# A routing step done batch by batch on VectorE, in a Fourier mixer with two expert layers

## The chip, the cores and the metric

One core of a Trainium2 chip runs the whole program. The metric is the time of one execution on the device in microseconds (us); lower is better. TensorE multiplies matrices, VectorE and ScalarE work elementwise, GpSimd and SyncE issue transfers here.

## The reference

Three steps follow one another on 4 x 2496 tokens of 256 numbers, all in fp32.

```
Y  = soft_threshold(complex_linear(rfft(x, axis=1)), 0.01);  x = irfft(Y)      # mixing over the sequence
logits = x @ w_gate + modality_bias[modality_id]                               # (9984, 8)
e_idx  = argmax(logits);  gate = 1 / (sum(exp(logits - max)) + 1e-9)
out[e_idx == e] = gate * (relu(x @ w1[e]) @ w2[e])                             # first expert layer
# second expert layer: a token goes to its best expert that has room (1248 each),
# the pairs taken in falling order of x @ w_gate2; then relu(x @ w1[e]) @ w2[e]
```

The change touches how `e_idx`, `gate` and the order of the tokens by expert are worked out for the first expert layer.

## The kernel before

**The mixing stage** (about the first 326 us) treats the four batches in units of two frequency slots, ten units to a batch, 40 in all. In each unit `u` TensorE transforms unit `u + 1` (`dft64_unit`, line 999), mixes unit `u` (`mix_unit`, L1014), transforms back unit `u - 1` (L1024), and then does steps of two neighbouring stages: first-stage pairs of the next batch (L988) and third-stage steps of the batch before (`third_step`). VectorE does in the same order `spectrum_low(u + 1)` (L1500 to L1505), `threshold(u)` (L1512 to L1520), its share of the first copies, and `third_copy(t)`. ScalarE does `spectrum_high`, the copy of the inverse transform, first copies and its part of `third_copy`. Every engine runs its own list strictly in order; semaphores join them.

**The third stage** has 44 steps `t` (`PAIRS`), 11 per batch (`PB`), each for two columns of 117 tokens. Step `t` transforms pair `t` back (L1038), transposes pair `t - 1` (L1059) and computes the logits of pair `t - 2` (L1052). VectorE adds the bias table to them and writes them to `lg` (L1556). `lg` holds 117 partitions x 88 columns x 8 experts, so 22 columns belong to a batch (`JB`). Batches 0 and 1 have their last logits at steps 12 and 23, in units 24 and 34; the third stage of the rest runs after the last unit, in a tail in which TensorE also transposes the second weights (L1075), VectorE copies them (L1585) and TensorE multiplies the copies with the second gate (L1086), in halves set by the hand-written `W2_HALVES`.

**The routing** starts when all logits are there. On VectorE, with each instruction linked to the next by a semaphore (`link`): maximum, difference, choice as a one-hot `oh` (L1590 to L1597), a scan that ranks tokens within an expert, counts per partition (L1604), sum of the exponentials (ScalarE, L1354) and its reciprocal (L1608). TensorE adds the counts over the partitions (L1120, L1121). VectorE turns the totals into tile bases and each token's place in the sorted list (L1611 to L1624), works out the expert of each of the 46 tiles (`tile_e`, L1634 to L1638), clears the list (L1640), casts an iota table for one-hots (`iotac`, L1641), and makes the operands of the list in four chunks (L1649 to L1654). TensorE multiplies these, 88 matmuls (L1126). The sum, copied on VectorE (L1657), is the list of rows by tile; with it GpSimd gathers the first tile's tokens and the tiles start. SyncE loads each tile's `w2` and ScalarE rounds `w1` (L1361) as soon as `tile_e` is known; ScalarE rounds `w2` at L1377.

Tensors are carved by hand out of three regions of the on-chip memory and reuse each other's place; the routing's tiles lay in `region_c` over the transform tables of the mixing stage, which are dead by then.

**The expert layers** then run to the end, about 1325 us, TensorE nearly always busy.

Of the kernel before, what the change touches and what calls it, by code (L numbers as in the profile page):

```python
# [19 lines left out]
I32 = mybir.dt.int32  # L20
F32R = mybir.dt.float32r
BF16 = mybir.dt.bfloat16
ALU = mybir.AluOpType
# [50 lines left out]
NEG = -1.6e38  # L74
W2_HALVES = (1, 1, 1, 4, 1, 1, 1, 1, 1, 1, 1, 1, 1, 1, 0, 0, 0)
# [116 lines left out]
def build(nc, A, out):  # L192
# [10 lines left out]
    with ctx:  # L203
# [93 lines left out]
        zeros = carve(region_b, b0, 870)  # L297
        b0 += 870
# [13 lines left out]
        b0 += GC * E  # L312
        b_vin = b0 = max(b0, E * KD * F + 2880)
# [13 lines left out]
        mx = rc(GC)  # L327
        dd = rc(GC * E).rearrange("p (j e) -> p j e", e=E)
        ex = rc(GC * E).rearrange("p (j e) -> p j e", e=E)
        wq = rc(GC * E).rearrange("p (j e) -> p j e", e=E)  # L330
        cm = rc(GC)
        oh = rc(GC * E).rearrange("p (e j) -> p e j", e=E)
        onesw = rc(GC * E)
        sc = rc(GC * E).rearrange("p (e j) -> p e j", e=E)
        sprev = rc(E)
        rcnt = rc(E)
        tots = rc(E)
        cmpt = rc(E * T1)
# [3 lines left out]
        gsum = rc(GC)  # L342
# [10 lines left out]
        LB = NT * LC // 2  # L353
        c0 = max(c0, 5 * LB)
        gbuf = rc(GC)
# [362 lines left out]
        def _(sp):  # L718
# [140 lines left out]
            sp.wait_ge(s_gb, 1)  # L859
# [118 lines left out]
        def _(pe):  # L978
# [139 lines left out]
            pe.wait_ge(s_cnt, 1)  # L1118
# [178 lines left out]
        def _(act):  # L1297
# [55 lines left out]
            act.wait_ge(s_d, 1)  # L1353
            act.activation(ex[0:TP, :, :], dd[0:TP, :, :], ACT.Exp).then_inc(s_exp, 1)  # L1354
# [130 lines left out]
        def _(v):  # L1485
# [54 lines left out]

            def third_copy(t):
# [24 lines left out]
            for u in range(UN):  # L1566
                if u + 1 < UN:
                    spectrum_low(u + 1)
                threshold(u)
                for p in first_pairs(u):  # L1570
                    if p % 2 == 0:
                        first_copy(p)
                if u == QN - 1:
                    bias_table()
                for t in third_steps(u):
                    third_copy(t)
            for n, t in enumerate(third_steps(UN)):
                third_copy(t)
                for half in w2_halves(n):
# [3 lines left out]
                    if half:  # L1583
# [3 lines left out]
            v.wait_ge(s_lg, PAIRS)  # L1587

            T = slice(0, TP)
            link(v.tensor_reduce(mx[T], lg[T], AX.X, ALU.max))  # L1590
            v.tensor_tensor(dd[T], lg[T], mx[T].unsqueeze(2).to_broadcast([TP, GC, E]), ALU.subtract).then_inc(s_d, 1)
            v.wait_ge(s_d, 1)
            link(v.tensor_scalar(wq[T], dd[T], 0.0, None, ALU.is_equal))
            link(v.tensor_tensor(wq[T], wq[T], rank8[T].unsqueeze(1).to_broadcast([TP, GC, E]), ALU.mult))
            link(v.tensor_reduce(cm[T], wq[T], AX.X, ALU.max))
            link(v.tensor_tensor(cm[T], cm[T], ok[T], ALU.mult))
            link(v.tensor_tensor(oh[T].rearrange("p e j -> p j e"), rank8[T].unsqueeze(1).to_broadcast([TP, GC, E]),  # L1597
                                 cm[T].unsqueeze(2).to_broadcast([TP, GC, E]), ALU.is_equal))
            link(v.memset(onesw[:, :], 1.0))
            link(v.tensor_tensor_scan(sc[T].rearrange("p e j -> p (e j)"), onesw[T], oh[T].rearrange("p e j -> p (e j)"),  # L1600
                                      0.0, ALU.mult, ALU.add))
            link(v.memset(sprev[:, 0:1], 0.0))
            link(v.tensor_copy(sprev[T, 1:E], sc[T, 0:E - 1, GC - 1]))
            v.tensor_tensor(rcnt[T], sc[T, :, GC - 1], sprev[T], ALU.subtract).then_inc(s_cnt, 1)  # L1604
            v.wait_ge(s_exp, 1)
            link(v.tensor_reduce(gsum[T], ex[T], AX.X, ALU.add))
            link(v.tensor_scalar(gsum[T], gsum[T], 1e-9, None, ALU.add))
            v.reciprocal(gbuf[T], gsum[T]).then_inc(s_gb, 1)  # L1608
# [24 lines left out]
            ct = cmpt[:, 0:E * T1].rearrange("p (t e) -> p t e", e=E)  # L1633
            link(v.tensor_scalar(cinc, cinc, float(TR), None, ALU.mult))  # L1634
            link(v.tensor_tensor(ct, cinc.unsqueeze(1).to_broadcast([P, T1, E]),
                                 tile0[:, :].unsqueeze(2).to_broadcast([P, T1, E]), ALU.is_le))
            link(v.tensor_reduce(val[:, 0:T1], ct, AX.X, ALU.add))
            v.tensor_scalar(tile_e[:, :], val[:, 0:T1], float(E - 1), None, ALU.min).then_inc(s_te, 1)  # L1638

            v.memset(list1[:, :], 0.0)  # L1640
            link(v.tensor_copy(iotac, iota128[:, :].unsqueeze(2).to_broadcast([P, P, LP])))  # L1641
            for g in range(LCH):
# [3 lines left out]
                if g >= 1:  # L1646
# [8 lines left out]
                                iotac[T, :, 0:LC], ALU.is_equal).then_inc(s_o1, 1)  # L1655
            v.wait_ge(s_l1, LCH)
# [200 lines left out]
```

## Time and profile before

| | |
|---|---|
| median of 3 runs | 1828.13 us (1821.31 to 1828.85) |
| the profiled execution | 1824.66 us, span 1822.7 us |
| TensorE busy | 1628.5 us, 89% |
| VectorE busy | 1152.2 us, 63% |
| ScalarE busy | 679.4 us, 37% |
| stretch 431 to 497 us, TensorE / VectorE busy | 31.16 / 42.49 us of 66, granted clock 0.50 |
| stretch 182 to 364 us, TensorE / VectorE busy | 178.05 / 74.92 us of 182, granted clock 0.94 |

The profile is of one execution; the span runs from its first instruction to its last, and its time is a little more. A granted clock of 1 is TensorE's 2.4 GHz, 0.5 is 1.2 GHz. All times in the rows are from the start of the span.

### The profile page before, as it was taken

The page shows a single profiled execution, that of the slowest core. Times are in us where ns is not written, and L with a number is a line of the kernel's source. Part 1 is how long each engine was busy: PE and PEld are TensorE (multiplying, and loading weights), DVE is VectorE, ACT ScalarE, POOL GpSimd, SP SyncE. Part 2 cuts the span into 40 slices and gives each one's busy share as a digit, 9 for nine tenths or more (in the row PEclk, how much of TensorE's full clock was granted, in tenths as well). Part 3 has the DMA queues.
Part 4 walks back from the last instruction along what each step waited for, and adds up shares of the span by engine and source line. Part 5 has one row for each costly group of instructions (what it writes and reads, how often), then busy time and mean ns, then how long its engine had stood idle before and what let it go on. Part 6 is the DMA issues. An engine that isn't in the chain of part 4 may idle for free.

```text
span 1822.7 us, 36229 instructions
## 1 busy us (share of the span) xinstructions
PE 1628.5 (89%) x13004; PEld 1490.6 (82%) x13004; DVE 1152.2 (63%) x2361; ACT 679.4 (37%) x1322; POOL 482.3 (26%) x441
## 2 busy tenths in 40 slices
PE   2999999994799999999999933898989899989898
PEld 1788889883399999999999923797979787879798
DVE  1464445225576766766677657869696969696951
ACT  0223333121066666666666600323232322222231
POOL 1111111100143444434444202031314140405042
PEclk7899999775599999999999955999998999899999
DMA  7667654645044444444444402020202021111110
GB/s 230 197 183 230 214 177 125 190 138 185 16 131 124 131 139 132 134 122 133 139 132 135 111 6 66 10 82 24 84 22 87 30 82 52 56 53 56 49 58 29
DMA packets 117290, 195.55 MB, mean 107 GB/s; under 512 B 16014, under 2 KB 94479, under 8 KB 113143
## 3 DMA queue, kind: packets, MB, share of 16 engines
q1 hardware_dynamic: 96134, 142.36, 24.5%
q0 software_dynamic: 21056, 51.80, 10.5%
q8 instruction: 70, 1.15, 0.3%
q14 instruction: 30, 0.24, 0.0%
HBM read 139.93 MB, written 54.19 MB: 107 GB/s over the span
## 4 chain that ended last, share of the span: by engine, by line
PE 76%; DVE 18%; DMA 3%; issue 2%; SPq 1%; ACT 0%; POOLq 0%; POOL 0%; DVEq 0%
PE ps L1170 15%; PE ps L1151 15%; PE ps L1246 10%; PE ps L1014 6%; PE ps L1232 5%; DVE region_b L598 5%; PE ps L1189 3%; PE ps L1209 3%; PE ps L1038 2%; PE ps L988 2%; PE ps L1086 2%; PE ps L1024 2%; PE ps L999 2%; PE ps L1126 2%; PE ps L1059 2%
## 5 line engine op out<-in xcount | busy, mean ns | idle before, releaser
L957 POOL DMA_INDIRECT region_b<-rows_after_moe,rows_of_expert x80 | 98.5, 1231 | 539.7 <-DVE rows_of_expert L698 517.8
L942 POOL DMA_INDIRECT region_a<-rows_mixed,rows_of_tile_now x92 | 138.0, 1499 | 374.4 <-DVE rows_of_tile_now L1676 267.7
L1170 PE MATMUL ps<-tile_w_high,tile_hidden_high 128*128 128x264 f32 x736 | 212.7, 289 | 0.0
L1151 PE MATMUL ps<-tile_x_high,tile_w_high 128*128 128x256 f32 x736 | 209.2, 284 | 1.7 <-issue 1.7
L1151 PE MATMUL ps<-tile_x_low,tile_w_high 128*128 128x256 f32 x736 | 209.1, 284 | 0.0
L1151 PE MATMUL ps<-tile_x_high,tile_w_low 128*128 128x256 f32 x736 | 209.0, 284 | 0.0
L1170 PE MATMUL ps<-tile_w_low,tile_hidden_high 128*128 128x264 f32 x736 | 208.8, 284 | 0.0
L1170 PE MATMUL ps<-tile_w_high,tile_hidden_low 128*128 128x264 f32 x736 | 208.5, 283 | 0.0
L1246 PE MATMUL ps<-expert_w_high,hidden_high 128*128 128x256 f32 (+1 forms) x640 | 191.9, 300 | 0.0
L1693 DVE TENSOR_TENSOR tile_w_low<-region_a,tile_w_high 128x1024 fp32r<-128x1024 f32 x92 | 114.3, 1242 | 119.1 <-ACT tile_w_high L1377 119.0
L1246 PE MATMUL ps<-expert_w_low,hidden_high 128*128 128x256 f32 (+1 forms) x640 | 185.8, 290 | 0.0
L1246 PE MATMUL ps<-expert_w_high,hidden_low 128*128 128x256 f32 (+1 forms) x640 | 185.2, 289 | 0.0
L1438 ACT ACTIVATE hidden_high<-ps 128x416 fp32r<-128x416 f32 x192 | 99.5, 518 | 223.8 <-PE ps L1232 223.8
L1232 PE MATMUL ps<-tokens_high,expert_w_high 128*128 128x416 f32 x384 | 148.5, 387 | 0.3 <-issue 0.2
L1151 PEld LDWEIGHTS ps<-tile_x_high,tile_w_high 128*128 128x128 f32 x736 | 141.9, 193 | 2.1 <-issue 2.1
L1151 PEld LDWEIGHTS ps<-tile_x_low,tile_w_high 128*128 128x128 f32 x736 | 142.0, 193 | 0.0
L1151 PEld LDWEIGHTS ps<-tile_x_high,tile_w_low 128*128 128x128 f32 x736 | 141.9, 193 | 0.0
L1170 PEld LDWEIGHTS ps<-tile_w_high,tile_hidden_high 128*128 128x128 f32 x736 | 138.9, 189 | 0.0
L1170 PEld LDWEIGHTS ps<-tile_w_low,tile_hidden_high 128*128 128x128 f32 x736 | 138.8, 189 | 0.0
L1170 PEld LDWEIGHTS ps<-tile_w_high,tile_hidden_low 128*128 128x128 f32 x736 | 138.1, 188 | 0.0
L1232 PE MATMUL ps<-tokens_low,expert_w_high 128*128 128x416 f32 x384 | 135.2, 352 | 0.0
L1232 PE MATMUL ps<-tokens_high,expert_w_low 128*128 128x416 f32 x384 | 134.9, 351 | 0.0
(228 smaller groups left out, 4076.5 us busy)
## 6 DMA issues: line engine op xcount, KB each, us to landing
region_a<-in_moe_w SPq DMA_DIRECT2D x46, 1024.0 KB, 5.4
region_c<-in_moe_w SPq DMA_DIRECT2D x16, 1024.0 KB, 6.2
rows_after_moe<-region_a SPq DMA_DIRECT2D x46, 260.0 KB
region_b<-stage_out SPq DMA_DIRECT2D x80, 128.0 KB, 3.0
stage_out<-region_a POOLq DMA_DIRECT2D x80, 128.0 KB, 3.3
region_a<-in_moe_w POOLq DMA_DIRECT2D x8, 1024.0 KB, 7.0
region_b<-in_moe_w SPq DMA_DIRECT2D x8, 1024.0 KB, 12.1
stage_out<-region_b SPq DMA_DIRECT2D x24, 320.0 KB
```

Of the source, the lines that this page charges most:

```text
L598: v.tensor_tensor(geb[:, 0:NT, :], bc_e(best, NTH), bc_c(at, NTH), ALU.is_ge).then_inc(s_ge, 1)
L942: pool.indirect_dma_start(xs[:, s, :], None, rows1, bass.IndirectOffsetOnAxis(ap=idx_now[:, s:s + 1], axis=0), bounds_check=TP * GC, oob_i ...
L957: pool.indirect_dma_start(xg[0:m, q, :], None, rows2, bass.IndirectOffsetOnAxis(ap=list_i[0:m, q:q + 1], axis=0), bounds_check=NT * P - 1, ...
L1014: last = pe.matmul(ps[:, 1, a * D:(a + 1) * D], lhs, w[:, r, k, :], start=(n == 0), stop=(n == len(parts) - 1))
L1151: last = pe.matmul(ps[:, 1 + f // 2, f % 2 * TR:(f % 2 + 1) * TR], w[:, k, f * P:(f + 1) * P], x[:, k, :], start=(n == 0), stop=(n == len( ...
L1170: last = pe.matmul(ps[:, 5 + s, 0:DG], h[:, f, s * P:(s + 1) * P], w[:, f, :], start=(f + n == 0), stop=(f == KF - 1 and n == 2))
L1189: last = pe.matmul(ps[SCH, 6, 0:GRP * n], ohb[:, g * GRP:(g + 1) * GRP, :].rearrange("p c e -> p (c e)"), geb[:, g * GRP:(g + 1) * GRP, 0: ...
L1209: last = pe.matmul(ps[:, 6, 64:64 + 2 * QT], row1h[:, g % 3, :, c - lo], lst[:, :, :, c], start=(c == 0), stop=(c == NT - 1))
L1232: last = pe.matmul(ps[:, 1 + n % 3, 0:CH], w[:, kk, f * P:(f + 1) * P], x[:, kk, c * CH:(c + 1) * CH], start=(i == 0), stop=(i == len(part ...
L1246: last = pe.matmul(ps[0:m, 4 + q % 2, 0:D], h[:, f, q * P:q * P + m], w[:, f, :], start=(f + i == 0), stop=(f == KF - 1 and i == 2))
L1438: act.activation(hth[:, f, c * CH:(c + 1) * CH], ps[:, 1 + n % 3, 0:CH], ACT.Relu).then_inc(s_hh, 1)
L1693: v.tensor_tensor(w2tl[:, ks, 0:D], w2now[:, ks, :], w2th[:, ks, 0:D].bitcast(F32), ALU.subtract).then_inc(s_w2tl, 1)
```

## The change

The choice, the ranks, the counts and the gate's sum of a batch are worked out on VectorE as soon as the logits of that batch are there: at step `ROUTE_AT[b]` the choice, at the next step the counts and the gate. So they run four times, over 22 columns each, the last of them where the routing stood before. The one-hot keeps a contiguous layout by batch (`oh`), a copy by expert (`ohe`) is made for the scan, `own` keeps each token's rank, and `off` the counts of the batches before less the scan's offset; at the end a product and a contiguous reduce put them together. ScalarE's exponential is split into four likewise. Clearing the list, the constants and the cast of `iotac` move to unit 10 (`route_setup`). The tile experts are worked out after the four chunks of list operands rather than before them. The new tiles lie in free parts of `region_a` and `region_b`.

```diff
+ROUTE_AT = [PB * (b + 1) + 1 for b in range(BATCH)]
...
-            sp.wait_ge(s_gb, 1)
+            sp.wait_ge(s_gb, BATCH)
...
-            pe.wait_ge(s_cnt, 1)
+            pe.wait_ge(s_cnt, BATCH)
...
+            def batch_exp(b):
+                act.wait_ge(s_d, b + 1)
+                act.activation(exb[0:TP, :, :], ddb[0:TP, :, :], ACT.Exp).then_inc(s_exp, 1)
...
                 for t in third_steps(u):
                     third_copy(t)
+                    if t in ROUTE_AT:
+                        batch_exp(ROUTE_AT.index(t))
...
+            def route_setup():
+                v.memset(onesw, 1.0)
+                v.memset(sprev[:, 0:1], 0.0)
+                link(v.memset(rcnt, 0.0))
+                v.memset(list1[:, :], 0.0)
+                link(v.tensor_copy(iotac, iota128[:, :].unsqueeze(2).to_broadcast([P, P, LP])))
+
+            def route_choice(b):
+                bs = slice(b * JB, (b + 1) * JB)
+                v.wait_ge(s_lg, (b + 1) * PB)
+                link(v.tensor_reduce(mxb[T], lg[T, bs, :], AX.X, ALU.max))
+                v.tensor_tensor(ddb[T], lg[T, bs, :], per_token(mxb[T]), ALU.subtract).then_inc(s_d, 1)
+                v.wait_ge(s_d, b + 1)
+                link(v.tensor_scalar(wqb[T], ddb[T], 0.0, None, ALU.is_equal))
+                link(v.tensor_tensor(wqb[T], wqb[T], rank_row(), ALU.mult))
+                link(v.tensor_reduce(cmb[T], wqb[T], AX.X, ALU.max))
+                link(v.tensor_tensor(cmb[T], cmb[T], ok[T, bs], ALU.mult))
+                link(v.tensor_tensor(oh[T, b, :, :], rank_row(), per_token(cmb[T]), ALU.is_equal))
+
+            def route_count(b):
+                link(v.tensor_copy(ohe[T], oh[T, b, :, :].rearrange("p j e -> p e j")))
+                link(v.tensor_tensor_scan(scb[T].rearrange("p e j -> p (e j)"), onesw[T],
+                                          ohe[T].rearrange("p e j -> p (e j)"), 0.0, ALU.mult, ALU.add))
+                link(v.tensor_copy(sprev[T, 1:E], scb[T, 0:E - 1, JB - 1]))
+                v.tensor_tensor(off[T, b, :], rcnt[T], sprev[T], ALU.subtract)
+                link(v.tensor_tensor(cntb[T], scb[T, :, JB - 1], sprev[T], ALU.subtract))
+                v.tensor_tensor(rcnt[T], rcnt[T], cntb[T], ALU.add).then_inc(s_cnt, 1)
+                link(v.tensor_tensor(wqb[T], scb[T].rearrange("p e j -> p j e"), oh[T, b, :, :], ALU.mult))
+                v.wait_ge(s_cnt, b + 1)
+
+            def route_gate(b):
+                bs = slice(b * JB, (b + 1) * JB)
+                v.tensor_reduce(own[T, bs], wqb[T], AX.X, ALU.add)
+                v.wait_ge(s_exp, b + 1)
+                link(v.tensor_reduce(gsum[T], exb[T], AX.X, ALU.add))
+                link(v.tensor_scalar(gsum[T], gsum[T], 1e-9, None, ALU.add))
+                v.reciprocal(gbuf[T, bs], gsum[T]).then_inc(s_gb, 1)
+                v.wait_ge(s_gb, b + 1)
+
+            def route_step(t):
+                for b in range(BATCH - 1):
+                    if t == ROUTE_AT[b]:
+                        route_choice(b)
+                    if t == ROUTE_AT[b] + 1:
+                        route_count(b)
+                        route_gate(b)
...
+                if u == QN:
+                    v.wait_ge(s_tab, 16 * 9)
+                    route_setup()
                 for t in third_steps(u):
                     third_copy(t)
+                    route_step(t)
...
-            v.wait_ge(s_lg, PAIRS)
-            link(v.tensor_reduce(mx[T], lg[T], AX.X, ALU.max))
...
-            v.reciprocal(gbuf[T], gsum[T]).then_inc(s_gb, 1)
+            route_choice(BATCH - 1)
+            route_count(BATCH - 1)
+            route_gate(BATCH - 1)
...
-            link(v.tensor_tensor(base1[T], base1[T], sprev[T], ALU.subtract))
-            link(v.tensor_tensor(sc[T], sc[T], base1[T].unsqueeze(2).to_broadcast([TP, E, GC]), ALU.add))
-            link(v.tensor_tensor(sc[T], sc[T], oh[T], ALU.mult))
-            link(v.tensor_reduce(cm[T], sc[T].rearrange("p e j -> p j e"), AX.X, ALU.add))
-            link(v.tensor_scalar(post[T].bitcast(I32), cm[T], -1.0, None, ALU.add))
+            link(v.tensor_tensor(base2[T], off[T], base1[T].unsqueeze(1).to_broadcast([TP, BATCH, E]), ALU.add))
+            link(v.tensor_tensor(wq[T], oh[T], base2[T].unsqueeze(2).to_broadcast([TP, BATCH, JB, E]), ALU.mult))
+            link(v.tensor_reduce(cm[T], wq[T].rearrange("p b j e -> p (b j) e"), AX.X, ALU.add))
+            link(v.scalar_tensor_tensor(post[T].bitcast(I32), cm[T], -1.0, own[T], ALU.add, ALU.add))
...
-            link(v.tensor_scalar(cinc, cinc, float(TR), None, ALU.mult))
...
-            v.tensor_scalar(tile_e[:, :], val[:, 0:T1], float(E - 1), None, ALU.min).then_inc(s_te, 1)
-            v.memset(list1[:, :], 0.0)
-            link(v.tensor_copy(iotac, iota128[:, :].unsqueeze(2).to_broadcast([P, P, LP])))
             for g in range(LCH):
...
+            link(v.tensor_scalar(cinc, cinc, float(TR), None, ALU.mult))
...
+            v.tensor_scalar(tile_e[:, :], val[:, 0:T1], float(E - 1), None, ALU.min).then_inc(s_te, 1)
             v.wait_ge(s_l1, LCH)
```

## Rows read from the trace of the kernel before

**Rows 1.** The page's chain of work that ended last, shares of the span.

```profile
PE 76%; DVE 18%; DMA 3%; issue 2%; SPq 1%; ACT 0%; POOLq 0%; POOL 0%; DVEq 0%
```

**Rows 2.** Busy time by stretch (count), granted clock, DMA share, GB/s.

```profile
core 0: us, PE busy (x) PEld busy (x) DVE busy (x) ACT busy (x) POOL busy (x), PEclk, DMA share, GB/s
457.25:486.30 29.05, 29.05 (x88) 12.76 (x88) 13.83 (x12) 0.00 (x0) 0.00 (x0) 0.50 0.00 0
```

**Rows 3.** Timeline, first part of the routing: start, duration, what [idle before, releaser].

```profile
430.94 0.18 DVE L1556 TENSOR_TENSOR region_b<-ps,region_b 117x16 f32<-117x16 f32 x1 [2.50 <-PE ps L1052]
431.15 0.89 DVE L1590 TENSOR_REDUCE region_c<-region_b 117x88 f32<-117x704 f32 x1
...
433.00 0.53 DVE L1593 TENSOR_SCALAR region_c<-region_c 117x704 f32<-117x704 f32 x1
...
435.69 1.86 DVE L1597 TENSOR_TENSOR region_c<-rank,region_c 117x704 f32<-117x704 f32 x1
...
438.45 1.62 DVE L1600 TENSOR_TENSOR_SCAN region_c<-region_c 117x704 f32<-117x704 f32 x1
...
440.44 0.17 DVE L1604 TENSOR_TENSOR region_c<-region_c 117x8 f32<-117x8 f32 x1
...
441.10 0.57 PE L1121 MATMUL ps<-region_c,ones 117*128 117x8 f32 x2
...
441.67 0.70 DVE L1608 RECIPROCAL region_c<-region_c 117x88 f32<-117x88 f32 x1
442.29 0.10 DVE L1611 COPY region_c<-ps 128x8 f32<-128x8 f32 x1
```

**Rows 4.** Timeline, second part of the routing, to the end of the list.

```profile
444.19 0.17 DVE L1619 TENSOR_TENSOR region_c<-region_c 117x8 f32<-117x8 f32 x1
...
446.24 1.85 DVE L1622 TENSOR_REDUCE region_c<-region_c 117x88 f32<-117x704 f32 x1
...
448.41 0.10 DVE L1625 MEMSET region_c<- 128x44 uint32 x1
...
449.25 0.17 DVE L1634 TENSOR_SCALAR region_c<-region_c 128x8 f32<-128x8 f32 x1
...
450.75 0.14 DVE L1640 MEMSET rows_of_tiles<- 128x94 int32 x1
...
452.54 1.21 DVE L1649 TENSOR_TENSOR region_c<-region_c,region_b 117x2024 bf16<-117x2024 bf16 x1
...
457.25 29.05 PE L1126 MATMUL ps<-region_c,region_a 117*128 117x184 bf16 x88 [15.57 <-DVE region_a L1654]
...
474.96 1.62 DVE L1654 TENSOR_TENSOR region_a<-region_c,region_b 117x2816 bf16<-117x2816 bf16 x1
```

**Rows 5.** Timeline: units 11, 35 and 36, then two steps of the tail.

```profile
122.55 0.69 DVE L1512 TENSOR_TENSOR region_a<-ps,region_c 128x512 f32<-128x512 f32 x1 [1.15 <-PE ps L1014]
...
299.93 0.18 DVE L1556 TENSOR_TENSOR region_b<-ps,region_b 117x16 f32<-117x16 f32 x1 [0.76 <-PE ps L1052]
...
303.86 0.69 DVE L1512 TENSOR_TENSOR region_a<-ps,region_c 128x512 f32<-128x512 f32 x1 [1.15 <-PE ps L1014]
...
306.46 1.07 PE L999 MATMUL ps<-region_c,region_b 128*128 128x128 f32 x8
...
380.56 0.17 DVE L1556 TENSOR_TENSOR region_b<-ps,region_b 117x16 f32<-117x16 f32 x1 [1.13 <-PE ps L1052]
...
383.86 1.23 DVE L1585 COPY region_c<-ps 128x1024 f32<-128x1024 f32 x1 [3.12 <-PE ps L1075]
...
386.73 1.86 PE L1086 MATMUL ps<-wg,region_c 128*128 128x8 f32 x16
```

**Rows 6.** Timeline of ScalarE, exponential and `w2`; the page's DMA issues, us to landing.

```profile
433.00 0.79 ACT L1354 ACTIVATE region_c<-region_c 117x704 f32<-117x704 f32 x1 [3.89 <-DVE region_c L1591]
...
496.03 1.05 ACT L1377 ACTIVATE tile_w_high<-region_a 128x1024 fp32r<-128x1024 f32 x1
...
region_a<-in_moe_w SPq DMA_DIRECT2D x46, 1024.0 KB, 5.4
```

More of the change, by code:

```diff
@@ L295, in build @@
         xtt = region_c[:, 5376:5376 + 2 * 4 * TP].rearrange("p (u q c) -> p u q c", u=2, q=4)
-        zeros = carve(region_b, b0, 870)
-        b0 += 870
+        zeros = carve(region_b, b0, ROW)
+        b0 += ROW
         mod = carve(region_b, b0, 2 * GC).bitcast(I32).rearrange("p (j w) -> p j w", w=2)
@@ L312, in build @@
         b0 += GC * E
+        ddb = carve(region_b, b0, JB * E).rearrange("p (j e) -> p j e", e=E)
+        b0 += JB * E
+        exb = carve(region_b, b0, JB * E).rearrange("p (j e) -> p j e", e=E)
+        b0 += JB * E
+        wqb = carve(region_b, b0, JB * E).rearrange("p (j e) -> p j e", e=E)
+        ohe = carve(region_b, b0, JB * E).rearrange("p (e j) -> p e j", e=E)
+        b0 += JB * E
+        scb = carve(region_b, b0, JB * E).rearrange("p (e j) -> p e j", e=E)
+        b0 += JB * E
+        onesw = carve(region_b, b0, JB * E)
+        b0 += JB * E
+        mxb = carve(region_b, b0, JB)
+        b0 += JB
+        cmb = carve(region_b, b0, JB)
+        b0 += JB
+        gsum = carve(region_b, b0, JB)
+        b0 += JB
+        sprev = carve(region_b, b0, E)
+        b0 += E
+        cntb = carve(region_b, b0, E)
+        b0 += E
+        rcnt = carve(region_b, b0, E)
+        b0 += E
+        gbuf = carve(region_b, b0, GC)
+        b0 += GC
+        own = carve(region_b, b0, GC)
+        b0 += GC
+        a2 = E * KF * D + 2 * KD * D + 2 * KF * D
+        oh = carve(region_a, a2, GC * E).rearrange("p (b j e) -> p b j e", b=BATCH, e=E)
+        a2 += GC * E
+        off = carve(region_a, a2, BATCH * E).rearrange("p (b e) -> p b e", e=E)
+        a2 += BATCH * E
+        assert a2 <= RA
         b_vin = b0 = max(b0, E * KD * F + 2880)
@@ L325, in rc @@
             return region_c[:, c0 - n:c0]
[L327 to L330, printed above, removed]
+        wq = rc(GC * E).rearrange("p (b j e) -> p b j e", b=BATCH, e=E)
         cm = rc(GC)
[L332 to L336, printed above, removed]
+        base2 = rc(BATCH * E).rearrange("p (b e) -> p b e", e=E)
         tots = rc(E)
+        LB = NT * LC // 2
+        c0 = max(c0, 5 * LB)
         cmpt = rc(E * T1)
@@ L341, in build @@
         base1 = rc(E)
-        gsum = rc(GC)
         list1 = sb("rows_of_tiles", [P, NT + 2], I32)
@@ L351, in build @@
         s_ch = ctx.enter_context(nc.semaphore("selection_chain"))
-        LB = NT * LC // 2
-        c0 = max(c0, 5 * LB)
-        gbuf = rc(GC)
         post = rc(GC)
@@ L1352, in _ @@
                 third_copy(t)
-            act.wait_ge(s_d, 1)
-            act.activation(ex[0:TP, :, :], dd[0:TP, :, :], ACT.Exp).then_inc(s_exp, 1)
+                if t == ROUTE_AT[BATCH - 2]:
+                    batch_exp(BATCH - 2)
+            batch_exp(BATCH - 1)
             act.wait_ge(s_wg, 2 * E)
@@ L1539, in bias_table, with per_token, rank_row @@
                 link(v.tensor_tensor(lb[T], lb[T], lg[T], ALU.add))
+            T = slice(0, TP)
+            def per_token(x, n=JB):
+                return x.unsqueeze(2).to_broadcast([TP, n, E])
+            def rank_row(n=JB):
+                return rank8[T].unsqueeze(1).to_broadcast([TP, n, E])
+            def route_setup():
[4 more added lines that the diff above has]
+                link(v.tensor_copy(iotac, iota128[:, :].unsqueeze(2).to_broadcast([P, P, LP])))
@@ L1574, in _ @@
                     bias_table()
+                if u == QN:
+                    v.wait_ge(s_tab, 16 * 9)
+                    route_setup()
                 for t in third_steps(u):
                     third_copy(t)
+                    route_step(t)
             for n, t in enumerate(third_steps(UN)):
                 third_copy(t)
+                route_step(t)
                 for half in w2_halves(n):
@@ L1586, in _ @@
                                   ps[:, 0:KD, :].rearrange("p k f -> p (k f)")).then_inc(s_wtc, 1)
-            v.wait_ge(s_lg, PAIRS)
-            T = slice(0, TP)
-            link(v.tensor_reduce(mx[T], lg[T], AX.X, ALU.max))
[L1591 to L1607, printed above, removed]
-            v.reciprocal(gbuf[T], gsum[T]).then_inc(s_gb, 1)
+            route_choice(BATCH - 1)
+            route_count(BATCH - 1)
+            route_gate(BATCH - 1)
             v.wait_ge(s_off, 1)
@@ L1631, in _ @@
             link(v.tensor_copy(qbf[T, 0:GC], qpos[T]))
-            ct = cmpt[:, 0:E * T1].rearrange("p (t e) -> p t e", e=E)
-            link(v.tensor_scalar(cinc, cinc, float(TR), None, ALU.mult))
-            link(v.tensor_tensor(ct, cinc.unsqueeze(1).to_broadcast([P, T1, E]),
-                                 tile0[:, :].unsqueeze(2).to_broadcast([P, T1, E]), ALU.is_le))
-            link(v.tensor_reduce(val[:, 0:T1], ct, AX.X, ALU.add))
-            v.tensor_scalar(tile_e[:, :], val[:, 0:T1], float(E - 1), None, ALU.min).then_inc(s_te, 1)
-            v.memset(list1[:, :], 0.0)
-            link(v.tensor_copy(iotac, iota128[:, :].unsqueeze(2).to_broadcast([P, P, LP])))
             for g in range(LCH):
@@ L1655, in _ @@
                                 iotac[T, :, 0:LC], ALU.is_equal).then_inc(s_o1, 1)
+            ct = cmpt[:, 0:E * T1].rearrange("p (t e) -> p t e", e=E)
+            link(v.tensor_scalar(cinc, cinc, float(TR), None, ALU.mult))
+            link(v.tensor_tensor(ct, cinc.unsqueeze(1).to_broadcast([P, T1, E]),
+                                 tile0[:, :].unsqueeze(2).to_broadcast([P, T1, E]), ALU.is_le))
+            link(v.tensor_reduce(val[:, 0:T1], ct, AX.X, ALU.add))
+            v.tensor_scalar(tile_e[:, :], val[:, 0:T1], float(E - 1), None, ALU.min).then_inc(s_te, 1)
             v.wait_ge(s_l1, LCH)
```

## The prediction

> **What bounds the kernel now.** I began with the chain of work that ended last: TensorE holds most of it and VectorE 18% [rows 1]. So TensorE's dense stages bound the kernel, and VectorE counts only where TensorE stands still for it. One such place is the routing between the last logits and the gathers. The table of stretches, read next, puts a floor under a part of it: from 457.25 to 486.3 TensorE is busy for 29.05 of 29.05 us with the 88 matmuls of the list, at a granted clock of 0.50 [rows 2]. That part cannot shrink through VectorE. Third, the timeline of the gap ahead of it, in two parts [rows 3, 4]: the last logits are written at 430.94, and the first matmul of the list starts at 457.25. The instructions of VectorE stand there end to end, each linked to the one before; TensorE does only two small products in it. So 26 us are VectorE's time alone, and an instruction taken out of them comes off the end. Last, the timeline of the earlier stages, where the added instructions are put [rows 5], and ScalarE's side and the weight loads [rows 6].
>
> **The sizes.** A linked fp32 instruction of 704 elements takes 0.89 us and the next starts 0.92 us after it; one of 8 takes 0.17 us [rows 3, 4]. A line through these two (my estimate: 0.16 us and 1.03 ns an element) gives 0.34 us for 176 elements, 0.37 with the handover. The equality test ran at twice the rate (0.53 for 704), which gives 0.25 for 176. The scan cost 1.62, which scales to 0.53 for 176; the reciprocal 0.70 for 88, which scales to 0.30 for 22.
>
> Two instructions read with long steps: the copy into `ohe` (32 bytes from element to element) and the product over `scb` (88 bytes). No row has these steps. The bounds are 0.34 (as if contiguous) and 0.57 (my estimate at 2.3 ns an element, from the rows at 352-byte steps: 1.86 and 1.85 us for 704, lines 1597 and 1622). I take 0.57 for both, as those rows are the only strided ones here; at the lower bound both together give 0.46 us more gain. The Trainium skill, "SBUF — State Buffer", section on the DMA port swizzle, says that accesses leaving a 16-byte line pay a penalty, which speaks for the upper bound at both steps; by it the sum is the one I take, without it the sum would be 10.8 in place of 10.4.
>
> **First stretch, from the first reduce (431.15) to the copy of the totals (442.29): 11.14 us before [rows 3].** Afterwards only the last batch, 22 columns and 176 elements, stands there. Choice: maximum, difference, rank product, maximum and comparison 5 x 0.37 = 1.85; equality 0.28; the mask over 22 elements 0.21; together 2.34. (The comparison's output is contiguous now; that is why it costs 0.37 and not a quarter of the strided row.) Count: copy 0.60, scan 0.58, last column 0.21, `off` 0.08, `cntb` 0.20, `rcnt` 0.08, product 0.60; together 2.35. Gate: `own` 0.34, sum 0.37, 1e-9 0.18, reciprocal and its wait 0.33; together 1.22. Sum 5.91, so 5.23 us go. TensorE's two products must be done by then: the counts are out 4.2 us after the start, and from their instruction's end (440.61) to the second product's end (441.10 + 0.57 = 441.67) it took 1.06 [rows 3]. That gives 5.3, under 5.91; if that cover is gone it costs the difference, some tenths.
>
> **Second stretch, 442.29 to 448.41: 6.12 before [rows 3, 4].** Up to `base1` at 444.19 (1.90) nothing changes. Then came the subtraction of `sprev`, a sum, a product and a strided reduce (1.85). Now come `base2` over 32 elements 0.22, a product 0.93, a contiguous reduce 0.93 and the fused `post` 0.28: 4.26 in all, so 1.86 go.
>
> **What is moved.** The tile experts, from 449.25 to 450.75, go behind the operands: 1.50. The clearing of the list and the cast of `iotac`, 450.75 to 452.54, go to unit 10: 1.79 [rows 4]. The 0.84 between 448.41 and 449.25 and the four chunks of operands stay, and so does the chain from the last list matmul to the first tile.
>
> **Sum.** 5.23 + 1.86 + 1.50 + 1.79 = 10.38 us off the path.
>
> **What the moved work costs where it goes.** (a) Setup in unit 10: my estimate is 2.2 us (the cast and the list's clearing 1.8, three small memsets 0.4). VectorE had waited 1.15 us before thresholding unit 11 at 122.55 [rows 5], so that starts about 1.05 late; TensorE needs its result only a unit later, and units are 5 to 9 us apart. Nothing on the path. (b) Batches 0 and 1: a choice of 2.34 in one unit, count and gate of 3.57 in the next. The tightest is batch 1 at unit 35. Logits are written at 299.93, count and gate run from 300.1 to 303.7, the low part of unit 37 (1.1 us) to 304.8, and thresholding starts near 304.85 in place of 303.86 [rows 5]. Its first result is out at 305.5. TensorE reaches the transform of unit 38 at 306.46 and only after it the mixing that asks for that result: 1.8 us to spare or more. (c) Batch 2, in the tail, has little else for VectorE: logits at 380.56, count and gate until 384.3, so the copy of transposed weights starts 0.5 later than 383.86 and ends 385.6, where TensorE reads it at 386.73 [rows 5]: 1.1 us to spare, the smallest margin. I cost all three at nothing. (d) ScalarE's exponentials are quarter size: from 0.79 for 704 [rows 6] I estimate 0.35. In the units it waits for VectorE's difference and then delays the next high part by about 0.3, which VectorE, busy with the choice, doesn't notice. (e) The queues. SyncE's store of the weights waits for the last batch's reciprocal, which is earlier. Behind it SyncE waits for the tile experts and holds only the loads of w2; GpSimd has only gathers behind its waits. ScalarE waits for the experts too, with the high part of the first weights behind it. The experts come after the fourth chunk, whose last instruction runs from 474.96 to 476.6 [rows 4]; with their 1.50 they are known near 478.1 of the old time scale, 467.7 of the new. The first w2 then lands 5.4 us later (median of 46 loads), near 474, and is wanted where line 1377 ran, 496.03, now 485.6 [rows 6]. Covered by 11 us. VectorE itself is done with them 8 us before the list's last matmul.
>
> **Result of the sum.** The profiled execution took 1824.66 us; less 10.4 it is 1814.3. The median of the three runs is 1828.13, from which the same step gives 1817.7. I put the forecast between the two, 1816.0.
>
> **Rivals.**
> Slower: the cover fails. If all inserted work (3 x 5.91 + 2.2 = 19.9 us) stood on TensorE's path, the time would be 1814.3 + 19.9 = 1834. It decides once more than 10.4 of the 19.9 are exposed. For it: TensorE is nearly always busy there and orders its instructions strictly. Against it: every margin above is over 1 us [rows 5]. 4 in 100.
> Partly exposed: one or two of the tight places (unit 35, the tail) cost together 2 to 6 us; 1816 to 1820 on the profile's clock. For it: the tail's clock wavers, and margins there are 1.1. 13 in 100.
> The wait changes hands, and this part of the change does nothing: experts or w2 arrive late, so that the moved 1.5 us is paid after the list. The time is then 1816 to 1817. Against it 11 us of cover and TensorE's unbroken 29.05 us [rows 2, 6]. 5 in 100.
> The clock: with a gap of 16 us in place of 26 ahead of the list, TensorE could run the list at the higher level. Price at most half of 29.05, so 1814.3 - 14.5 = 1800. Against it: the clock stayed at 0.50 (1.2 GHz of 2.4) through 29.05 busy us [rows 2]. The Trainium skill, "TensorE: Matmul & The Clock Gate", section "What's actually happening", says that activity releases the throttle; by that rule the list would be the place for it, and the trace does not agree for these matmuls. 3 in 100.
> The forecast holds the remaining 75; its own range is 1811 to 1821.
>
> **Numbers.** About 0.5%, 9.1 us, is what can be told from no change. 10.4 us is only just over it, and the three runs before spread over 7.5 us, so that of the forecast's 75 some 54 come out beyond the bound; with the clock rival faster is 0.57. Slower is 0.04. The rest, 0.39, is within. The range is 1808 to 1824: below, the fastest run before (1821.3) less 10.8, and a little of the clock's case; above, the slowest run (1828.9) less 5.
>
> **What would show it.** In the profile after: about 15.9 us from the last logits' end to the first list matmul, where 26.1 stood; 88 list matmuls still in 29 us at 0.50; the experts behind the fourth chunk; no new wait of TensorE for VectorE in units 11 to 39 nor for the w2 copies of the tail; one `ohe` copy near 0.57. The prediction is wrong if the stage before the list ends later than 431, or if the list phase's clock moves.

## The result and the profile after

The median of 15 runs is 1820.0 us (1808.23 to 1822.83), beside 1828.85 us (1821.01 to 1836.73) for 15 runs of the kernel before on the same chips. The ratio, estimated from all these runs and not from the two medians, is 0.9942, 95% interval 0.9925 to 0.9958: 10.6 us less, 7.7 to 13.7 by the interval. The medians alone are 8.85 us apart. The profiled execution took 1814.07 us against 1824.66, its span 1812.1 against 1822.7.

Timeline of the changed kernel, from the last logits to the list (start, duration, what). These lines answer to [rows 3] and [rows 4].

```profile
430.19 0.17 DVE L1646 TENSOR_TENSOR region_b<-ps,region_b 117x16 f32<-117x16 f32 x1 [2.51 <-PE ps L1077]
430.39 0.34 DVE L1592 TENSOR_REDUCE region_b<-region_b 117x22 f32<-117x176 f32 x1
...
432.39 0.34 DVE L1599 TENSOR_TENSOR region_a<-rank,region_b 117x176 f32<-117x176 f32 x1
432.76 0.32 DVE L1603 COPY region_b<-region_a 117x176 f32<-117x176 f32 x1
433.12 0.53 DVE L1604 TENSOR_TENSOR_SCAN region_b<-region_b 117x176 f32<-117x176 f32 x1
...
434.25 0.45 DVE L1610 TENSOR_TENSOR region_b<-region_b,region_a 117x176 f32<-117x176 f32 x1
...
434.83 0.58 PE L1146 MATMUL ps<-region_b,ones 117*128 117x8 f32 x2
...
435.56 0.29 DVE L1620 RECIPROCAL region_b<-region_b 117x22 f32<-117x22 f32 x1
435.88 0.17 DVE L1687 COPY region_c<-ps 128x8 f32<-128x8 f32 x1
...
440.24 0.10 DVE L1700 MEMSET region_c<- 128x44 uint32 x1
...
441.07 1.21 DVE L1715 TENSOR_TENSOR region_c<-region_c,region_b 117x2024 bf16<-117x2024 bf16 x1
...
445.79 29.04 PE L1151 MATMUL ps<-region_c,region_a 117*128 117x184 bf16 x88 [10.38 <-DVE region_a L1720]
```

The last logits stand at 430.19 and the list's first matmul at 445.79: 15.6 us in place of 26.3, so 10.7 us left the chain of VectorE. The list itself and its clock are as in [rows 2]:

```profile
445.80:474.90 29.10, 29.03 (x88) 12.70 (x88) 15.21 (x17) 2.01 (x2) 0.00 (x0) 0.50 0.11 36
```

Where the work went: the setup in unit 10 with thresholding of unit 11 behind it, thresholding of unit 36 behind batch 1, the w2 copy of the tail behind batch 2, and the experts and what ScalarE waits for. They answer to [rows 5, 6].

```profile
120.09 1.70 DVE L1586 CAST region_b<-iota 128x3072 bf16<-128x3072 f32 x1
...
122.83 0.69 DVE L1544 TENSOR_TENSOR region_a<-ps,region_c 128x512 f32<-128x512 f32 x1
...
303.75 0.68 DVE L1544 TENSOR_TENSOR region_a<-ps,region_c 128x512 f32<-128x512 f32 x1
...
379.75 0.29 DVE L1620 RECIPROCAL region_b<-region_b 117x22 f32<-117x22 f32 x1
380.07 1.22 DVE L1680 COPY region_c<-ps 128x1024 f32<-128x1024 f32 x1
383.02 1.86 PE L1111 MATMUL ps<-wg,region_c 128*128 128x8 f32 x16
...
466.36 0.19 DVE L1727 TENSOR_SCALAR tile_expert<-val 128x46 int32<-128x46 f32 x1
467.45 2.01 ACT L1393 ACTIVATE tile_w_high<-region_b 128x1024 fp32r x2 [35.47 <-DVE tile_expert L1727]
484.27 1.05 ACT L1409 ACTIVATE tile_w_high<-region_a 128x1024 fp32r<-128x1024 f32 x1
```

The bracket that is missing behind 122.83, 303.75 and 380.07 is what to read: before, VectorE had idled ahead of each; now it goes straight on. TensorE doesn't follow suit. From thresholding of unit 10 to that of unit 39 both kernels take 204.9 us (117.8 to 322.7 before; 117.3 to 322.2 after), to within 0.1 us.

### The profile page after: what moved, and what is told of

The parts are those of the page before. It is cut to its first block, busy times and chain, and to the rows that moved or that the text cites. A ratio compares the mean times of both kernels' runs of the same rounds, so it can differ in the third digit from the quotient of the medians.

```text
span 1812.1 us, 36297 instructions
## 1 busy us (share of the span) xinstructions
PE 1629.7 (90%) x13004; PEld 1490.5 (82%) x13004; DVE 1159.3 (64%) x2420; ACT 679.4 (37%) x1325; POOL 479.9 (26%) x441
## 4 chain that ended last, share of the span: by engine, by line
PE 76%; DVE 17%; DMA 3%; issue 2%; SPq 1%; ACT 0%; POOLq 0%; POOL 0%; DVEq 0%
PE ps L1195 15%; PE ps L1176 15%; PE ps L1271 10%; PE ps L1039 6%; PE ps L1257 6%; DVE region_b L623 5%; PE ps L1214 3%; PE ps L1234 3%; PE ps L1063 2%; PE ps L1013 2%; PE ps L1111 2%; PE ps L1049 2%; PE ps L1024 2%; PE ps L1084 2%; PE ps L1151 2%
```

## The experiments

**1. The moves alone,** on the kernel before (its tiles in `region_c` put in another order, so that the experts' scratch survives the chunks).

```diff
+                if u == QN:
+                    v.wait_ge(s_tab, 16 * 9)
+                    v.memset(list1[:, :], 0.0)
+                    link(v.tensor_copy(iotac, iota128[:, :].unsqueeze(2).to_broadcast([P, P, LP])))
...
+            ct = cmpt[:, 0:E * T1].rearrange("p (t e) -> p t e", e=E)
...
```

> The kernel before with only the two moves: clearing of the list and cast of iotac in unit 10, tile experts behind the fourth chunk. Theory (the gain is a sum of independent pieces of VectorE's chain, and what is moved is hidden): from the last logits' write to the first list matmul 3.3 us less than before, 26.3 to 23.0 (1.50 + 1.79), the list still 29.05 us of TensorE, the time 3.3 us lower, ratio 0.998. Rival (experts or weights late): the stretch from the first list matmul to the first tile's matmul grows by 1 to 2 us.

The gap from last logits to list is 23.01 us (434.60 to 457.61), before 26.31: 3.30 less, as worked out. From the list's end to the first tile's matmuls it takes 11.1 us (486.66 to 497.74), before 10.9 (486.30 to 497.19): experts and weights are not late by the 1 to 2 us of the rival. The ratio, 0.9987 (0.9968 to 1.0006), can't show 3 us; the gap can.

**2. The batches alone,** both moves undone in the changed kernel.

```diff
-                v.memset(list1[:, :], 0.0)
-                link(v.tensor_copy(iotac, iota128[:, :].unsqueeze(2).to_broadcast([P, P, LP])))
...
             link(v.tensor_copy(qbf[T, 0:GC], qpos[T]))
+            ct = cmpt[:, 0:E * T1].rearrange("p (t e) -> p t e", e=E)
...
+            v.memset(list1[:, :], 0.0)
+            link(v.tensor_copy(iotac, iota128[:, :].unsqueeze(2).to_broadcast([P, P, LP])))
             for g in range(LCH):
```

> The changed kernel with both moves undone (experts ahead of the operands, clearing and iotac ahead of them too), the batches kept. Theory: 3.3 us of the gain go, 7.4 stay: from the last logits to the first list matmul 18.9 us, ratio near 0.996. Rival (the gain comes from the moves, or the batches' work costs in the units what it saves at the end): ratio near 0.998 to 1.0.

The gap is 18.89 us (437.82 to 456.71), ratio 0.9963 (0.9941 to 0.9984). 26.31 - 18.89 = 7.42 for the batches, 3.30 for the moves, together 10.72 and measured together 10.71: the parts add up. The rival in which the batches give nothing falls by the gap.

**3. All batches at the end,** ScalarE's exponentials with them.

```diff
-                    route_step(t)
...
-            route_choice(BATCH - 1)
-            route_count(BATCH - 1)
-            route_gate(BATCH - 1)
+            for b in range(BATCH):
+                route_choice(b)
+                route_count(b)
+                route_gate(b)
```

> The changed kernel with all four batches' choice, count and gate done one after the other behind the last logits; nothing of them is in the units or the tail. Theory (the inserted work is free where it stands, 5.5 us a batch): the gap before the list grows by 3 x 5.5 = 16.5 us over the changed kernel, to about 32; the time is 16.5 us above the changed kernel, 6 us above before, ratio 1.003. Rival (the cover fails, so that a good part of the 16.5 was paid in the units): the stages before the last logits get shorter by what was paid, and the time rises by less than 16.

```profile
439.94 0.17 DVE L1643 TENSOR_TENSOR region_b<-ps,region_b 117x16 f32<-117x16 f32 x1 [2.50 <-PE ps L1077]
...
471.99 29.05 PE L1151 MATMUL ps<-region_c,region_a 117*128 117x184 bf16 x88 [10.47 <-DVE region_a L1716]
```

The gap is 32.05 us, 16.45 more than in the changed kernel, 5.5 a batch. Units 10 to 39 take 204.9 us here too: with the batches' work out of them they are no shorter, so it had cost nothing there. For batch 2, in the tail, whose length varies by itself (below), the waits decide: from 200 us to the last logits TensorE waits for VectorE three times, 4.0 us in all, and it does so in the kernel before, in the changed one and here. The ratio is 1.0022 (1.000 to 1.0044), 0.0080 or about 15 us above the changed kernel's, where 16.5 were expected. The same instructions, split into batches but not moved, would have made the kernel no faster; by the gap, the place alone is worth 16 us.

**4. and 5. How much cover there is.** One and four more casts of `iotac` behind each of the first three batches, 1.7 and 7.1 us a place.

```diff
                         route_gate(b)
+                        for _ in range(n):     # n = 1, n = 4
+                            link(v.tensor_copy(iotac, iota128[:, :].unsqueeze(2).to_broadcast([P, P, LP])))
```

> The changed kernel with one more cast of iotac (1.7 us, linked) on VectorE behind the gate of each of batches 0, 1 and 2: 5.2 us more in the units and the tail. Theory (each place has over a microsecond of cover beyond what the change uses): thresholding of unit 36 starts later, TensorE doesn't; at most some tenths exposed at the w2 copy of the tail; the gap before the list stays 15.6 us, ratio as the changed kernel within 0.1%. Rival (no cover left): 5 us more, ratio 0.997.

> The changed kernel with four more casts of iotac behind the gate of each of batches 0, 1 and 2: 7 us at each place, 21 in all. Theory (cover of 1.7 to 5 us at the three places): 10 to 13 us of the 21 are exposed as idle time of TensorE that names VectorE, in units 26, 36 and in the tail's w2 steps; ratio about 1.000. Rival A (no cover): all 21 exposed, 1.006. Rival B (VectorE has room for everything there): under 4 exposed, 0.996.

One cast: units 10 to 39 again 204.9 us, TensorE's waits for VectorE up to the last logits again three, 3.9 us, gap 15.6, ratio 0.9945 (0.9923 to 0.9967). Free, as expected. Four casts: ratio 1.0078 (1.0054 to 1.0102). TensorE's waits for VectorE between 200 and 445 us then are, by line (us in total, times, longest):

```profile
PE ps L1111 <- DVE region_c L1682: 7.9, 4, 4.0
PE ps L1024 <- DVE spectrum_low L1532: 4.6, 1, 4.6
PE ps L1077 <- DVE region_b L1648: 2.1, 1, 2.1
```

The changed kernel has only the first of these, 4.0 us in the same stretch, and the wait for the counts of the last batch. So 10.6 us of the 21 show as waits, the size expected, but the time rose by 1.37% over the changed kernel, 25 us. The theory had the waits right and the time, a ratio of 1.000, too low; the 1.006 of rival A lies within the interval, but its 21 us of waits are not there. Units 10 to 39 take 217.0 us (120.8 to 337.7), 12 more. Two waits are 6.7 of them; the rest is that TensorE is busy for 210.3 us with the same 1448 matmul records that take it 204.9 in the changed kernel. The granted clock of 240 to 280 us is 0.91 and of 280 to 340 it is 0.94, in the changed kernel 1.00 in both. So a wait costs more than itself here: behind it the same matmuls take longer, at a lower clock. The last w2 steps and logits take 116.8 us against 101.5, at a clock of 0.65 against 0.71; how much of that the third place costs I can't say to better than some us, as the tail's length varies by itself (below).

**6. TensorE busy in the gap.** Products with no use ahead of the list, 4 before the counts and 10 behind them.

```diff
+            keep_busy(4)
             pe.wait_ge(s_cnt, BATCH)
...
+            keep_busy(10)
```

with

```
def keep_busy(n):
    for _ in range(n):
        pe.matmul(ps[:, 2, 0:D], ident[:, :], w2f[:, 1, 6, :], start=True, stop=True)
```

> The changed kernel, TensorE given 4 idle products (fp32, 256 columns) ahead of its wait for the counts and 10 behind the two products of the counts, in a bank nothing reads; the results are not used. Theory (the list phase is bound by TensorE at the lower clock, 0.50; steady work ahead of it could lift the clock): if the clock rises, list matmuls come closer together, the list takes 18 to 24 us in place of 29 and VectorE's chunks (4.7 us each) become its bound; ratio 0.988 to 0.991. Rival (these list matmuls never lift or hold the clock): clock 0.50 throughout, the list 29 us, ratio as the changed kernel, 0.994.

The stretches around it (busy time and count of TensorE, its weight loads, VectorE, ScalarE, GpSimd; granted clock, DMA share, GB/s):

```profile
431.00:436.00 5.00, 4.79 (x16) 4.10 (x16) 2.71 (x10) 0.99 (x3) 0.00 (x0) 0.50 1.02 415
436.00:441.00 5.00, 4.37 (x22) 3.43 (x21) 4.52 (x18) 0.00 (x0) 0.00 (x0) 0.91 1.03 412
441.00:446.00 5.00, 1.22 (x6) 0.74 (x4) 4.75 (x13) 0.00 (x0) 0.00 (x0) 1.00 0.41 156
446.00:451.00 5.00, 2.41 (x8) 1.18 (x9) 4.93 (x5) 0.00 (x0) 0.00 (x0) 0.62 0.00 0
451.00:456.00 5.00, 5.00 (x17) 2.23 (x16) 2.21 (x2) 0.00 (x0) 0.00 (x0) 0.50 0.00 0
...
447.00:448.00 1.00, 0.00 (x0) 0.00 (x0) 1.00 (x1) 0.00 (x0) 0.00 (x0) 0.58 0.00 0
448.00:448.60 0.60, 0.01 (x1) 0.02 (x1) 0.57 (x2) 0.00 (x0) 0.00 (x0) 0.50 0.00 0
```

The products did lift the clock to 1.00. They ended at 442.22, VectorE still had its operands to make, and while TensorE stood idle the clock fell back: it is 0.50 in the row ahead of 448.59, where the list begins. The list then ran at 0.50 throughout, its matmuls 0.33 us apart, and took 29.05 us. So neither theory was put to the test: the clock can be lifted in the gap, but it was gone before the list, and what these matmuls would take at 1.00 no run shows. The ratio, 0.9936 (0.9911 to 0.9961), is the changed kernel's within its interval.

**7. Probes in idle places.** What do read steps cost VectorE, and what bounds the list?

```diff
             pe.wait_ge(s_route, 1)
+            w_flat = r1h[0:TP, 1, :, :].rearrange("p r c -> p (r c)")
+            x_flat = lst1[0:TP, 1, :, :, :].rearrange("p m q c -> p (m q c)")
+            for w_step, x_step in ((1, 1), (0, 1), (1, 0), (0, 0)):
+                for c in range(8):
+                    pe.matmul(ps[:, 2, 0:2 * NT],
+                              r1h[0:TP, 1, :, c] if w_step else w_flat[:, c * P:(c + 1) * P],
+                              lst1[0:TP, 1, :, :, c] if x_step else x_flat[:, c * 2 * NT:(c + 1) * 2 * NT],
+                              start=True, stop=True)
...
+            v.wait_ge(s_w1, 16 * E)
+            flat = scb[T].rearrange("p e j -> p (e j)")
+            for step in (1, 2, 4, 8, 22, 88):
+                link(v.tensor_copy(flat, region_b[T, 0:176 * step:step]))
+            for step in (1, 2, 4, 8, 22, 88):
+                link(v.tensor_tensor(flat, region_b[T, 0:176 * step:step], onesw[T], ALU.mult))
             v.wait_ge(s_l1, LCH)
```

> The changed kernel with probes in idle places, their results unused. On VectorE, behind the experts: copies of 176 fp32 elements read at steps of 1, 2, 4, 8, 22 and 88 elements, then products with the same six steps. Theory (a step costs by its length, as the 352-byte rows suggest): copies 0.25 at step 1, rising with the step to 0.5 or more at 88; products 0.34 to 0.57. Rival (the cost comes from the shape of the pattern, not from the step): all products alike near 0.34. On TensorE, behind the list: 8 matmuls each of the list's form with both operands as in the list (44-byte steps), stationary operand contiguous, moving operand contiguous, both contiguous. Theory (the moving operand's steps bound the list): 0.33 us apart, 0.33, then 0.26 or less, and 0.26. Rival (a fixed issue cost): 0.33 in all four.

This kernel ran once, 1816.2 us; only its trace is read. VectorE, 176 elements, us by step in elements: copies 0.25, 0.25, 0.32, 0.33, then 0.36 to 0.38; products 0.34 at 1 and 2, 0.48 at 4 and 8, 0.55 at 22, 0.59 at 88. The products came out as in the theory; the copies rose to 0.38 and not to the 0.5 or more that it had. Two of the rows, the products at steps 1 and 8:

```profile
470.27 0.34 DVE L1741 TENSOR_TENSOR region_b<-region_b 117x176 f32<-117x176 f32 x1
...
471.53 0.48 DVE L1741 TENSOR_TENSOR region_b<-region_b 117x176 f32<-117x176 f32 x1
```

The edge lies between steps of 8 bytes and of 16. The Trainium skill, "SBUF — State Buffer", section on the DMA port swizzle, has a penalty for leaving a 16-byte line and full bandwidth with two hits in one; by that rule, the measured edge (8-byte steps free, 16-byte steps not) agrees.

TensorE: one of the last weight loads with the moving operand in steps, and the 15 that followed with it contiguous.

```profile
481.95 0.13 PEld L1161 LDWEIGHTS ps<-region_c,region_a 117*128 117x128 bf16 x1 [0.20 <-issue]
482.60 2.27 PEld L1161 LDWEIGHTS ps<-region_c,region_a 117*128 117x128 bf16 x15 [0.18 <-issue]
```

All 16 matmuls whose moving operand lies in 44-byte steps stand 0.33 us apart, whether the stationary one is contiguous or not. The 16 with a contiguous moving operand take 2.3 us, 0.14 apart, at the same clock of 0.50. So at that clock, at which the list of this layout ran in every profile, it is the steps of its moving operand that bound it.

**8. Busy ahead of the first tile.** Ten such products behind the list, while the first rows are gathered.

```diff
             pe.wait_ge(s_route, 1)
+            for _ in range(10):
+                pe.matmul(ps[:, 2, 0:D], ident[:, :], w2f[:, 1, 6, :], start=True, stop=True)
```

> The changed kernel, TensorE given 10 idle products (fp32, 256 columns, unused) while it waits for the first tile's rows. Theory (the first tile's matmuls run at 0.50 because TensorE idled for 8 us ahead of them): the clock is 1.0 when the first tile starts and its hidden part, 6 us from 485.7 in the changed kernel, takes 3 to 4; 2 to 3 us gained, ratio 0.993. Rival (the first tile waits for ScalarE and VectorE anyway): under 0.5 us.

The first tile's matmuls take from 496.10 to 503.76 to reach its second layer, 7.7 us; in the changed kernel 485.70 to 494.55, 8.9. The clock was 1.00 at 494 to 496, while TensorE stood idle for 2.37 us and ScalarE and VectorE split the rows, and 0.50 again at 498 to 500. 1.2 us is between the two theories; the ratio is 0.9936 (0.9913 to 0.9959).

**9. and 10. The list with a contiguous moving operand,** and with 14 busy products besides.

```diff
-        lst1 = region_c[:, 0:4 * LB].bitcast(BF16).rearrange("p (u m q c) -> p u m q c", u=2, m=2, c=LC)
-        q1h = region_c[:, 4 * LB:5 * LB].bitcast(BF16).rearrange("p (q c) -> p q c", c=LC)
+        lst1 = region_c[:, 0:4 * LB].bitcast(BF16).rearrange("p (u c m q) -> p u c m q", u=2, m=2, c=LC)
+        q1h = region_c[:, 4 * LB:5 * LB].bitcast(BF16).rearrange("p (c q) -> p c q", c=LC)
...
-                                     lst1[0:TP, g % 2, :, :, c],
+                                     lst1[0:TP, g % 2, c, :, :],
...
+                act.activation(lst1[0:TP, g % 2, :, 0, :], q1h[0:TP], ACT.Copy, scale=part[0:TP, 0:1]).then_inc(s_qa, 1)
```

> The changed kernel with the list's moving operand laid out so that its 184 columns are contiguous; VectorE's column one-hots and one product then run with an inner broadcast (2.3 us in place of 1.2 each, estimate from 2024 elements at one a cycle), the other product goes to ScalarE. Theory (44-byte steps of the moving operand cost 0.33 against 0.14 us a matmul, as in the probes): the list is no longer bound by TensorE but by VectorE's four chunks of 6.2 us: from the first chunk's start to the list's end 4 x 6.2 + 3.3 = 28 us in place of 33.8, the time 5 to 6 us below the changed kernel, ratio 0.991. Rival (writing and reading across the new layout costs VectorE or ScalarE more than that): chunks of 8 us, no gain, 0.994 or more.

> The same, and TensorE kept busy with 14 unused products (fp32, 256 columns) while it waits for the first tile's rows. Theory: as with ten products before, the clock rises in the wait and drops again near the first tile's start; about 1 us more than with the layout alone, ratio 0.990. Rival: the products end behind the rows and delay the first tile by up to 1 us, ratio 0.992.

Timeline of the contiguous one, one chunk and the list:

```profile
453.60 2.27 DVE L1725 TENSOR_TENSOR region_c<-region_c,iota 117x2024 bf16<-117x2024 bf16 x1
456.02 2.27 DVE L1728 TENSOR_TENSOR region_c<-region_c 117x2024 bf16<-117x2024 bf16 x1 [0.16 <-DVE region_c L1725]
458.21 1.62 DVE L1730 TENSOR_TENSOR region_a<-region_c,region_b 117x2816 bf16<-117x2816 bf16 x1
...
453.62 3.34 PE L1154 MATMUL ps<-region_c,region_a 117*128 117x184 bf16 x22 [11.93 <-DVE region_a L1730]
459.88 3.59 PE L1154 MATMUL ps<-region_c,region_a 117*128 117x184 bf16 x22 [2.92 <-DVE region_a L1730]
466.20 3.13 PE L1154 MATMUL ps<-region_c,region_a 117*128 117x184 bf16 x22 [2.73 <-DVE region_a L1730]
472.52 3.59 PE L1154 MATMUL ps<-region_c,region_a 117*128 117x184 bf16 x22 [3.19 <-DVE region_a L1730]
```

A chunk of 22 matmuls takes 3.1 to 3.6 us in place of 7.3, and TensorE now waits for VectorE's 6.3 us chunks. From the last logits to the list's end it is 39.6 us (436.48 to 476.11) against 44.6: 5.0 less. That is the 5 to 6 us expected. The ratio to before is 0.9914 (0.9893 to 0.9935), so this version is faster than the kernel before. Its lead over the changed one, 0.28%, is as large as expected, but the two intervals overlap, and the times alone don't show it; the stretch in the profile does. The clock is not the same here: 0.65 from 453.6 to 476.1, with 0.99 in the wait behind the first chunk. In the trace of the version with busy products (experiment 10) it is 0.50 throughout and the chunks take 3.6 us, so the contiguous layout needs no higher clock for its gain. With the busy products the first tile reaches its second layer 17.7 us after the list's end (477.17 to 494.88) in place of 18.7 (476.11 to 494.79): the theory's 1 us in the profile, which the ratio, 0.9911 (0.9890 to 0.9932), can't show.

## Why the prediction came out

**The sum.** 10.38 us were predicted to leave the chain, 10.71 did; the ratio says 10.6. Term by term:

| | predicted | measured |
|---|---|---|
| first stretch after | 5.91 | 5.49 (430.39 to 435.88) |
| second stretch after | 4.26 | 4.36 (435.88 to 440.24) |
| behind it, kept | 0.84 | 0.83 |
| moved (experts, setup) | 1.50 + 1.79 | 3.30 (experiment 1) |

**The term that was mis-sized** is the reading with steps, 0.57 us for each of two instructions: the copy measured 0.32 and the product 0.45. The scaling from the 352-byte rows was wrong for the copy, since a copy of fp32 starts from 0.25 and not 0.34 (probes), and too high for the product. For the copy the probe at the same 32 bytes gives 0.33 and so accounts for it. For the product the probe at 88 bytes gives 0.55 and at 352 bytes 0.59, so the length of the step explains only 0.04 of the 0.12 by which it came out shorter; in the kernel it took 0.45 to 0.50 over the batches, and why it is faster there than in the probe stays open. The rule of the 16-byte line (the Trainium skill, "SBUF — State Buffer", section on the DMA port swizzle) was right about there being a penalty at both steps, and wrong as support for its full size. The second stretch came out 0.10 longer: 0.05 because the fused `post` took a slot of 0.33 and not 0.28, and 0.06 in its first, unchanged part, 1.96 in place of 1.90.

**The cover** held in all three places, and experiments 3 and 4 show that it wasn't luck: taking the work out shortens the units by nothing and removes none of TensorE's waits in the tail. The setup took 2.1 us (119.72 to 121.82), against 2.2. Thresholding of unit 36 was to be 0.99 late and was 0.3 (303.75, with unit 10 standing 0.5 earlier in this trace than before, which puts the undisturbed time near 303.4). The smallest margin was said to be 1.1 us at the w2 copy: VectorE's copy ended 1.7 us before TensorE's use, 381.3 and 383.0. ScalarE waited 0.24 us in unit 24 for the difference.

**Experts behind the chunks:** known at 466.55 (467.7 predicted, with the list at 446.9; it began at 445.79), 17.7 us ahead of `w2`'s rounding at 484.27.

**The rivals.** Failing cover: not here, and experiment 5 puts its price higher than my count of exposed microseconds, since TensorE's clock fell too. The clock rival: the clock stayed at 0.50, as forecast. Its price, at most half of 29 us, was not put to the test: no profile has a matmul of the stepped list at 1.00, also not that of experiment 6. What the runs do show is that the clock is not the whole story: at 0.50 a contiguous moving operand alone brings a matmul from 0.33 to 0.14 us (experiment 7). The statement that the list's part cannot shrink through VectorE was wrong: with VectorE writing another layout it went from 29.0 us to 22.5 (experiment 9). Full busy time was read there as a floor, and it was none.

**The time.** 1816.0 was put between two anchors, and the measured median is 1820.0. The step was right; the anchor was low. The kernel before has a median of 1828.85 over 15 runs, and the profiled execution, at 1824.66, was one of its faster ones. Taken from the median the sum would have given 1818.5. The 0.57 for a gain of more than 9.1 us is not decided: the ratio's 10.6 us lies above, but its interval begins at 7.7 and the medians are 8.85 apart.

**A sign that held by luck.** The prediction called itself wrong if the stage before the list ended later than 431. The last logits stood at 430.2. In the traces of experiments 6 to 10, whose program is the same up to there, they stood at 431.9 to 440.6 us. What shows that the stages before were not lengthened is the unchanged waits and the 204.9 us, not this sign. The gap, from the end of the last logits, was put there at about 15.9 us; its own sum makes it 15.75 (26.13 less 10.38), and it measured 15.43.

## What to carry to other kernels

Where one engine's linked chain stands between two stages of another, its length can be read off the timeline instruction by instruction, and what can be done per batch belongs into the idle brackets of the stages before, up to the first instruction that TensorE waits for; count that margin ahead of time, and expect more than the overrun when it is exceeded. A matmul stage that is busy to the last tenth isn't thereby at its floor: compare the spacing of its matmuls with that of a contiguous one before believing it. A gain of half a per cent is judged by the stretch of the trace in which it lies, not by single executions.

## What the runs showed of the hardware

- A moving operand in 44-byte steps (bf16, 184 columns) costs 0.33 us a matmul, a contiguous one 0.14, both at a granted clock of 0.50; steps of the stationary operand cost nothing that shows (0.14 to 0.15 us a weight load against 0.12 to 0.14, same spacing).
- With the stepped matmuls TensorE counts as busy throughout, and its granted clock stays at 0.50 for the 29 us, in the kernel before, the changed one and experiments 1 to 8. It rose to 1.00 under 256-column fp32 products ahead of the list (experiment 6) and fell again with TensorE idle, before the list began. Behind the first contiguous chunk of experiment 9 it was 0.99.
- Where VectorE's work was made to outlast its cover by waits of 6.7 us in units 10 to 39 (experiment 5), the same matmuls kept TensorE busy for 5.4 us more, at a clock of 0.97 in place of 1.00.
- VectorE, 176 fp32 elements: read steps of 8 bytes are free, 16 bytes add 0.14 us to a product and 0.07 to a copy, 352 bytes 0.25 and 0.13 (experiment 7).
- The tail between the first w2 copy and the last logits is the same program in all kernels but for batch 2's routing and casts. Without experiment 5 it takes 101.5 to 108.3 us in the profiled executions, with a granted clock of 0.71 in the shortest and 0.67 in the longest. The start of the run up to unit 10 takes 115.9 to 121.8, and what follows the list's end 1333.1 to 1338.0 (the kernels with added work there left out). The units between take 204.9 or 205.0 us every time but in experiment 5. So this kernel's scatter of some 15 us comes from these three parts; how it divides among them in a single run is not shown.
